# Gated MLP by Strassen's scheme: softmax stages packed into the middle of a chunk of slots, and the order in which w_out is fetched and split

**Trace summary.** The page is one execution under the profiler, slowest core; times in us unless marked ns, Lnnn a source line. Parts: engine busy times, 40 slices in busy tenths (PEclk is TensorE's granted clock), DMA queues, the critical chain, the costliest instruction groups (busy, mean ns, idle before and its releaser), DMA issues.

```text
span 1553.6 us, 26503 instructions
## 1 busy us (share of the span) xinstructions
PE 1485.1 (96%) x10232; PEld 1324.1 (85%) x10232; DVE 812.2 (52%) x1627; ACT 783.7 (50%) x1610; POOL 734.9 (47%) x801
## 2 busy tenths in 40 slices
PE   5786999999999999999999999999999999999999
PEld 3675889798888888889899898888989888889887
DVE  4564667676776766677853352343243334234222
ACT  3452544445354454544445574465465556456444
POOL 1554654655555456555754443434344343434342
PEclk9887999999999999999999999999999999999999
DMA  8836978888888897678665344335426345424331
GB/s 294 279 139 224 328 265 262 255 283 262 274 257 271 260 291 238 213 253 288 204 221 191 115 151 168 114 124 184 134 96 223 96 142 176 141 97 162 117 118 66
DMA packets 162765, 309.76 MB, mean 199 GB/s; under 512 B 14160, under 2 KB 102224, under 8 KB 162640
## 3 DMA queue, kind: packets, MB, share of 16 engines
q0 software_dynamic: 48240, 163.34, 33.1%
q1 hardware_dynamic: 114400, 144.72, 27.4%
HBM read 263.45 MB, written 44.56 MB: 198 GB/s over the span
## 4 chain that ended last, share of the span: by engine, by line
PE 88%; DVE 4%; DMA 2%; issue 2%; ACT 2%; POOL 1%; SPq 1%; DVEq 0%; POOLq 0%; ACTq 0%
PE bank L542 82%; PE bank L626 3%; DMA wy_raw<-w_out 2%; DVE g_lo L942 1%; DVE yl_raw L962 1%; PE bank L556 1%; PE bank L576 1%; POOL yl L1110 1%; PE bank L593 1%; PE bank L565 1%; PE bank L614 0%; DVE x L982 0%; ACT yh L804 0%; DVE a L923 0%; DVE stat L920 0%
## 5 line engine op out<-in xcount | busy, mean ns | idle before, releaser
L1143 POOL TENSOR_TENSOR g3l<-g3l_raw,g3h 128x384 fp32r<-128x384 f32 x192 | 198.7, 1035 | 431.8 <-ACT g3h L862 431.5
L1041 DVE TENSOR_TENSOR total<-bank,kept 128x384 f32<-128x384 f32 x192 | 106.9, 557 | 469.9 <-PE bank L542 243.8
L542 PE MATMUL bank<-yh,wy 128*128 128x288 f32 x1344 | 301.7, 302 | 3.0 <-DVE x L982 2.9
L1110 POOL TENSOR_TENSOR yl<-yl_raw,yh 128x576 fp32r<-128x576 f32 x168 | 239.4, 1446 | 64.1 <-ACT yh L804 64.0
L542 PE MATMUL bank<-a_hi,g_hi 128*128 128x288 f32 x768 | 238.2, 310 | 30.1 <-DVE yl_raw L948 19.5
L542 PEld LDWEIGHTS bank<-yh,wy 128*128 128x128 f32 x1344 | 224.5, 189 | 31.8 <-issue 31.6
L542 PE MATMUL bank<-a_lo,g_hi 128*128 128x288 f32 x768 | 230.9, 301 | 0.0
L542 PE MATMUL bank<-a_hi,g_lo 128*128 128x288 f32 x768 | 230.4, 300 | 0.0
L542 PE MATMUL bank<-wo3h,g3l 128*128 128x512 f32 x576 | 227.9, 396 | 0.0
L542 PE MATMUL bank<-xh,wi_lo 128*128 128x384 f32 x672 | 227.4, 338 | 0.0
L542 PE MATMUL bank<-xh,wi_hi 128*128 128x384 f32 x672 | 227.4, 338 | 0.0
(11 more groups left out here) (99 smaller groups left out, 2581.9 us busy)
## 6 DMA issues: line engine op xcount, KB each, us to landing
wy<-wy_scratch POOLq DMA_DIRECT2D x147, 512.0 KB, 4.9
w_raw<-w_gate SPq DMA_DIRECT2D x48, 512.0 KB, 4.4
w_raw<-w_val SPq DMA_DIRECT2D x48, 512.0 KB, 5.4
wi_hi<-w_scratch POOLq DMA_DIRECT2D x47, 512.0 KB, 4.0
wi_lo<-w_scratch POOLq DMA_DIRECT2D x47, 512.0 KB, 4.7
wi_hi<-w_scratch POOLq DMA_DIRECT2D x47, 384.0 KB, 5.5
wi_lo<-w_scratch POOLq DMA_DIRECT2D x47, 384.0 KB, 6.0
wy_scratch<-wy SPq DMA_DIRECT2D x21, 512.0 KB, 4.0
```

What stands on the lines that cost most here:

```text
L542: done = e.matmul(out, a, b, start=first and c == 0, stop=last and c == n - 1, skip_group_check=again)
L1041: e.tensor_tensor(total[t % 2][:, :], sums[k != 1][:, 0:TT], kept[(0, 2, 1, 3)[k]][:, :], ALU.add).then_inc(sems["sum"], 1)
L1110: e.tensor_tensor(yl[c][:, :, :], y[c][:, :, :], yh[c][:, :, :].bitcast(F32), ALU.subtract).then_inc(sems["yl"], 1)
L1143: e.tensor_tensor(gl[t % GR][:, :], ramp_raw[t % GR][:, :], gh[t % GR][:, :].bitcast(F32), ALU.subtract).then_inc(sems["gl"], 1)
```

**Old kernel.**

| | before |
|---|---|
| median of 3 runs | 1555.12 us |
| profiled execution, its own time | 1555.48 us |
| its span | 1553.6 us |
| TensorE busy (share of the span) | 1485.1 us (96%) |
| VectorE / ScalarE / GpSimd busy | 812.2 / 783.7 / 734.9 us |
| mean granted clock of TensorE | 0.979 |
| TensorE's share of the chain of work that ended last | 88% |
| transfer wy_raw<-w_out's share of that chain | 2% |

**Reference program.**

```python
def _attn_ref(q, k, v, p):                      # 8 batches, 8 heads, 576 tokens, head 64, 32 packed rows
    p_packed = sm_attn(p, k, v)                 # softmax attention, scale 1/8
    return sm_attn(q, p_packed, p_packed)

def _moe_ref(x, w_gate, w_val, w_out):          # x 4608x512, d_ff 1536
    g = x @ w_gate
    silu = g * (1.0 / (1.0 + np.exp(-g)))
    val = x @ w_val
    return silu * val @ w_out

def _moe2_ref(x, w_in, w_out):                  # x 4608x512, d_ff 2048
    h = x @ w_in
    g = np.where(h >= 1, h, np.where(h <= -1, 0.0, (h + 1) ** 2 / 4.0))
    return g @ w_out

def reference(**kwargs):
    x = _attn_ref(q, k, v, p).transpose(0, 2, 1, 3).reshape(4608, 512)
    return _moe2_ref(_moe_ref(x, w_gate, w_val, w_out), w_in, w2_out)
```

**Patch.** Each engine still does the same work. In each round the softmax stages move: scores1 and soft1 from slots 0 to 3 into slots 0 and 1, turn1 to scores2 from slots 6 to 12 into slots 3 to 8, and back to turn2 from slots 14 to 20 into slots 9 to 16. The prep of w2_in goes to slots 17 to 22, with its load at slot 3 and its store at slot 23. The three plain blocks of each part of w_out (0, 1 and 6 of seven) are split ahead of the mixed ones, those of the first part in the head; the next part is fetched as soon as three plain blocks are split and the four mixed ones are made: at slots 2 and 16 of round 0 in place of 9 and 19. Last, the mix of y that P7 reads is made one slot later, and the fold of P1 waits for fewer sums.

```diff
@@ -41,6 +41,7 @@
 AT_Y = {"P1": 7, "P2": 10, "P5": 11, "P6": 12, "P3": 13, "P7": 14, "P4": 15}
 NY_W = 7 * CHUNKS
 RING_Y = 8
+MADE_Y = (0, 1, 6, 2, 3, 4, 5)
 
 NF = DF2 // P
 NPAIR = NF // 2
@@ -124,6 +125,8 @@
         put("load_v", 1)
         stage("pack_T", 0)
         stage("scores2", 0, 0), stage("scores2", 0, 1)
+        for n in range(3):
+            put("cut_wy", MADE_Y[n])
         put("mix_wy", 0)
         put("load_q", 1)
         stage("back", 0, 0)
@@ -140,19 +143,19 @@
         for c in range(NB):
             at[PERCHUNK * c + 1].append(("build",))
         if x < B:
-            for slot, name, g in ((0, "scores1", 0), (2, "scores1", 1), (3, "soft1", 0), (3, "soft1", 1),
-                                  (6, "turn1", 0), (6, "recip1", 0), (7, "turn1", 1), (7, "recip1", 1), (8, "pack", 0),
-                                  (10, "pack_T", 0), (11, "scores2", 0), (12, "scores2", 1), (14, "back", 0),
-                                  (15, "exp2", 0), (15, "back", 1), (16, "norm2", 0), (16, "exp2", 1), (16, "back", 2),
-                                  (17, "norm2", 1), (17, "exp2", 2), (18, "norm2", 2), (18, "turn2", 0),
-                                  (19, "turn2", 1), (20, "turn2", 2)):
+            for slot, name, g in ((0, "scores1", 0), (1, "scores1", 1), (1, "soft1", 0), (1, "soft1", 1),
+                                  (3, "turn1", 0), (3, "recip1", 0), (4, "turn1", 1), (4, "recip1", 1), (5, "pack", 0),
+                                  (6, "pack_T", 0), (7, "scores2", 0), (8, "scores2", 1), (9, "back", 0),
+                                  (10, "exp2", 0), (11, "norm2", 0), (11, "back", 1), (12, "exp2", 1),
+                                  (13, "norm2", 1), (13, "back", 2), (13, "turn2", 0), (14, "exp2", 2), (14, "norm2", 2),
+                                  (15, "turn2", 1), (16, "turn2", 2)):
                 at[slot].append((name, x, g))
             if x + 1 < B:
-                at[3].append(("load_pk", x + 1))
-                at[9].append(("load_v", x + 1))
-                at[13].append(("load_q", x + 1))
-            at[20].append(("cut_a", x, 0))
-            at[22].append(("cut_a", x, 1))
+                at[2].append(("load_pk", x + 1))
+                at[6].append(("load_v", x + 1))
+                at[9].append(("load_q", x + 1))
+            at[16].append(("cut_a", x, 0))
+            at[18].append(("cut_a", x, 1))
         else:
             at[6].append(("load_x", 0))
             for k in range(4):
@@ -163,24 +166,21 @@
             at[4].append(("load_wo3", 0))
             for c in range(2):
                 at[8 + 2 * c].append(("cut_wo3", 0, c))
-        if r == 0:
-            at[1].append(("load_w2", 0))
-        if r < B - 1:
-            at[17].append(("load_w2", r + 1))
-        for k, slot in enumerate((5, 6, 7, 9, 11, 13, 15) if r else (10, 11, 12, 13, 15, 19, 20)):
+        at[3].append(("load_w2", r))
+        for k, slot in enumerate((17, 18, 18, 19, 20, 21, 22)):
             at[slot].append(("prep", r, k))
-        at[17 if r else 21].append(("store_w2", r))
+        at[23].append(("store_w2", r))
         if r == 0:
             at[0][:0] = ("turn2", 0, 2), ("cut_a", 0, 1)
-            for n, slot in enumerate((1, 2, 3, 4, 5, 6, 7, 10, 11, 15, 16, 17, 18, 19, 20, 21, 23)):
-                at[slot].append(("cut_wy", n))
-            at[9].append(("load_wy_raw", 1))
-            at[14].insert(0, ("mix_wy", 1))
-            at[19].append(("load_wy_raw", 2))
+            at[2].append(("load_wy_raw", 1))
+            at[16].append(("load_wy_raw", 2))
+            at[14].append(("mix_wy", 1))
             at[22].append(("mix_wy", 2))
+            for n, slot in enumerate((2, 3, 4, 5, 7, 9, 15, 16, 17, 18, 19, 20, 21, 23)):
+                at[slot].append(("cut_wy", 7 * ((n + 3) // 7) + MADE_Y[(n + 3) % 7]))
         if r == 1:
-            for n, slot in enumerate((0, 1, 2, 3)):
-                at[slot].insert(0, ("cut_wy", 17 + n))
+            for n in range(4):
+                at[n].insert(0, ("cut_wy", 14 + MADE_Y[3 + n]))
         return at
 
     def multiply_y(self, g, c):
@@ -203,8 +203,10 @@
         if e == 4:
             self.put("cut_y", g, 0)
         if e == 7:
-            for k in (1, 2, 3):
-                self.put("mix_y", g, k)
+            self.put("mix_y", g, 1)
+            self.put("mix_y", g, 2)
+        if g and e == 0:
+            self.put("mix_y", g - 1, 3)
         if g and e < 3:
             for c in range(2 * e + 1, 2 * e + 3):
                 self.put("cut_y", g - 1, c)
@@ -502,6 +504,10 @@
         def loads_of(i):
 
             return len(range(NY_W + (i - NY_W) % RING_Y, i + 1, RING_Y))
+
+        def made_wy(i):
+
+            return 7 * (i // 7) + MADE_Y.index(i % 7) + 1
 
         def stored_wy(q, i):
 
@@ -643,7 +649,7 @@
                     g, c = args
                     i, product = 7 * g + c, PRODUCTS_Y[c]
                     if i < NY_W:
-                        q.wait_ge("wy_lo", i + 1)
+                        q.wait_ge("wy_lo", made_wy(i))
                     else:
                         q.wait_ge(f"wy_in{i % RING_Y}", 16 * loads_of(i))
                     q.wait_ge("yl", i + 1)
@@ -969,7 +975,7 @@
                             m, h = {"P1": (0, 0), "P5": (2, 1), "P6": (0, 1), "P7": (2, 0)}[product]
                             part = x3[place_x3(g // CHUNKS, h)[0]][:, m + d, :]
                             q.wait_ge("product_y", multiplied(g, c, d))
-                            q.wait_ge("sum_y", 8 * g)
+                            q.wait_ge("sum_y", 8 * (g - 1) + (6 if product == "P1" else 8))
                             e.tensor_tensor(part, acc[d if product != "P5" else 2 + d][:, 0:HALF], part, ALU.add
                                             ).then_inc(sems["kept_y"], 1)
                     for d in range(2):
@@ -1082,7 +1088,7 @@
                                     ALU.mult).then_inc(sems["a_ready"], 1)
                 elif name == "cut_wy":
                     i, = args
-                    q.wait_ge("wy_hi", i + 1)
+                    q.wait_ge("wy_hi", made_wy(i))
                     w = wy[i % RING_Y]
                     of = wy_mix[i % RING_Y][:, 1] if 1 < i % 7 < 6 else wy_block(i)
                     if i >= RING_Y:
@@ -1183,12 +1189,14 @@
                                     ).then_inc(sems[f"w_raw{i % 2}"], 16)
                 elif name == "load_wy_raw":
                     m, = args
-                    q.wait_ge("wy_lo", 7 * m)
+                    if m:
+                        q.wait_ge("wy_lo", 7 * m - 4)
+                        q.wait_ge("mixed_wy", 4 * m)
                     e.dma_start(wy_raw[:, :, :], w_out[2 * NJ * m * P:2 * NJ * (m + 1) * P, :].rearrange("(f p) n -> p f n", p=P)
                                 ).then_inc(sems["wy_raw"], 16)
                 elif name == "cut_wy":
                     i, = args
-                    q.wait_ge("wy_lo", i + 1)
+                    q.wait_ge("wy_lo", made_wy(i))
                     e.dma_start(wy_dram[i], wy[i % RING_Y].bitcast(F32)[:, :, :, :]
                                 ).then_inc(sems[f"wy_out{i % RING_Y}"], 16)
                 elif name == "load_w2":
```

**Predicted.** TensorE was taken to bound the kernel nearly everywhere, with its idle time and the clock lost behind it to win. 1555 - 20 (round 0) - 12 (steady rounds) + 1 (prep) = about 1524 us, range 1508 to 1543.

**Outcome.** The edit hardly moved the run time (-0.31%).

The kernel after takes 1550.79 us (median of 9 runs, 1548.68 to 1553.28), the kernel before 1556.06 us in the same runs. The ratio is 0.9969, 95% interval 0.9959 to 0.9979: faster by 0.3%, where 2% were forecast. The time lies above the stated range.

What follows compares the result with a forecast made beforehand.

Steps and rivals of the forecast that it cites:

- -20 us in round 0: Round 0: earlier w_out fetches and plain blocks split first remove 19.8 us TensorE idle; clock and costs counted, net about -20 us.
- -12 us in the steady rounds: Steady rounds: softmax stages put among products win part of about 4 us in each of seven rounds, about -12 us.
- +1 us in the last round: Last round: prep beside the splits of x may cost 1 us, off the path or nearly.
- the 3 us set against it: Round 0: block 8's split in slot 9 precedes the product whose buffer it needs; three more head splits; about 3 us.
- The term for the clock: Round 0, after the long wait: granted clock 0.76 and 0.68 over 5.02 and 11.34 busy us, another 4.8 us to win.
- about 4 us lost per round in slots 16 and 17: Steady rounds: exp and norm stages meet a chunk start without products; waits, slower build and slow matmuls, about 4 us each.
- a crowded slot 1: Steady rounds: scores1, soft1 and a build share slot 1, ScalarE waiting for VectorE's maximum with no product behind; half remains.
- The way to a slower kernel that the forecast named: Slot 1 stall with clock drop, 5 us or more over the old in seven rounds: about 1568 us; slower chance 0.05.

**Why the prediction was wrong.**

The forecast was 1524 us by -20 us in round 0, -12 us in the steady rounds and +1 us in the last round. The kernel takes 1550.79 us for 1556.06 us before.

**The main cause.** The change moves VectorE's four mixes of w2_in from slot 5 (slot 10 in round 0) to slot 17 of each round, where GpSimd splits y. There three of the four take 1.54 to 1.64 us for 0.42 us, the four together 5.2 us for 1.5 us, and the fold of a product behind them on VectorE comes late: TensorE waits 3.6 us for it in a steady round and 5.6 us in the last, and then starts its matmuls 0.24 us apart for 0.13 us, at the lower of its two clocks. With the mixes alone moved to slot 6 the kernel took 1516.68 us, 34 us less, and all its waits for folds from 200 to 784 us came to 2.3 us for 25.3 us. With the mixes left in slot 17 and GpSimd's four splits there replaced by fills that read nothing, three of the mixes took 0.42 us again (the first 0.52 us) and the kernel 1509.42 us. Either alone takes the stall away; together they leave little room for another cause.

The Trainium skill, SBUF — State Buffer, section "Who interferes with whom", says that a VectorE instruction with two SBUF inputs contends with a GpSimd instruction that reads SBUF and not with one that only writes it. The runs agree: 1.54 to 1.64 us beside a split, 0.42 us beside a fill, and build's low part, which reads a bank of PSUM, kept its length (1.29 us for two) beside GpSimd's split of a.

**Round 0: right in mechanism, wrong in its sizes.** The forecast took 20 us from this round for the earlier fetches of w_out. That the fetches had held ScalarE, and through VectorE TensorE, was right: the waits of 6.2 and 13.6 us are gone and the round fell from 116.3 to 89.1 us, by 27.2 us for the 20 forecast. Of the 3 us set against it, for a split that waits for a product to free its buffer and for three more splits in the head, little showed: from 60 us to the end of that round the only wait of TensorE over 1 us is 4.58 us at 103.09 us, and it stands behind the mixes of w2_in; the head grew by 0.9 us. But the 27.2 us are not the fetches' alone: put on the kernel before, the w_out part brings 17 us in this round, less than the 20 us, and the other 10 us came only with the other moves. The term for the clock, 4.8 us, came near by luck. It took a granted clock of 0.76 over the 5.02 busy us from 120 to 135 us as the price behind the wait, but these lie ahead of the wait (125.02 to 138.66 us) and ran at 1.00. And it left out the matmuls behind the wait of 6.2 us, which ran at 0.67 from 80 to 85 us, a loss of about 1.6 us.

**Softmax stages: right, and sized too small.** The forecast saw about 4 us lost per round in slots 16 and 17 and expected half to remain, as a crowded slot 1 would make a new stall. (Half of 4 us in seven rounds is 14 us and not the 12 us that went into the sum, and a new stall of 5 us in seven rounds less the 20 us of round 0 gives 1570 us and not 1568; neither matters here.) With the mixes of w2_in moved to slot 6, rounds 2 to 5 take 88.1 us for 92.0 us: nearly all of the 4 us are won, and behind slot 1's build TensorE waits 0.7 us (0.9 us in round 0 and 1.0 us in round 1). The way to a slower kernel that the forecast named, a new stall with a loss of clock in each round, did come in kind, but in slot 19, behind slot 17's mixes, and by other work.

**Prep: the step that failed.** Prep is the work on w2_in, which the change gathers in slots 17 to 22. "Prep beside the splits of x in the last round may cost 1 us, off the path or nearly" was the only price put on prep. Its mixes in the steady rounds were not priced at all, though they moved into slot 17, one of the two that had just been named as without products to cover them. By their old length they would have taken 1.5 us of VectorE there. What they took was 5.2 us, and rounds 1 to 6 came out 10.4 us longer than before. The run that kept the mixes in slot 17 beside fills took 529.5 us for these six, the kernel after 562.0 us, the kernel before 551.6 us: the meeting costs 32.5 us in them and hides a gain of 22.1 us. By the run with the mixes moved, which loses 6 us in round 1 to a late load, it is 27.8 and 17.4 us. The last round and the ramp cost 11.4 us more than before and not 1 us. The run with the mixes moved still has 4.3 us of this, and 2.3 of them are not prep's: there TensorE waits 2.3 us for VectorE's gate product, which stands behind the fourth mix of y (1.64 us) and a split of x (2.15 us), and with the fourth mix of y put back in its old place this wait is gone. Putting it back and moving the mixes of w2_in at once was not run.

**What to carry to other kernels.**

When an instruction is moved, price it by what its new neighbours do on the other engine and not by its old row: in these runs VectorE's work on two SBUF tensors was short where GpSimd was idle or only wrote (0.42 us) and long beside its splits (1.5 to 1.6 us), and work with one input in PSUM stayed as it was. Look at the slot that a change frees, since what is moved into it takes the place of what was moved out; here moving one step by eleven slots was worth 34 us, six times the whole change. And the first sign of this meeting was a busy total that grew while the instruction count stayed the same (VectorE's 812.2 to 849.8 us).

**What the runs showed of the hardware.**

A row of short VectorE instructions beside a row of GpSimd splits moves ahead by one for each split: three mixes of 0.42 us took 4.6 us while four splits took 6.28 us, 1.57 us each. The splits themselves hardly pay: alone one takes 1.4 us. It counts where in GpSimd's row a mix begins: one that began as a split was ending, 0.20 us ahead of the next, took 0.53 us, one that began 0.23 us behind the start of a split took 1.49 us, and TensorE's wait behind them was 3.6 us in the first case and 4.6 us in the second. The fourth mix of y, moved by one slot, met the splits too and went from 0.80 to 1.63 us (the mean of all 24 chunks); putting it back still made the kernel slower, by 5 us, as it set the mixes of w2_in behind the split.
